# Transposed rows copied by ScalarE, softmax sums from a column of ones, bias tables on GpSimd, later loads, and another order at attention's end

## The diff under test

- Values carry 65 columns a head, the last of them ones, so the value multiply also yields the row sum. The accumulator reads of ScalarE go, and VectorE adds the guard and takes the reciprocal only after the value multiply.
- The row transposes of TensorE go ahead of the value multiply, and ScalarE copies them out.
- VectorE makes the bias tables of the first pair of heads; GpSimd makes the other three ahead of its weight splits (`biases` gets the engine as an argument).
- Fewer fillers (`keep_busy`) at the start. Loads 4 to 7 of queries and keys, the second values and the router wait for the first scores; expert 0's first weights are loaded inside the first batch's steps.
- At attention's end the picked rows are multiplied first and the first slot's rows added behind them, by a multiply with the identity that accumulates. GpSimd computes the skipped rows' numbers ahead of reading the first slot. The loads of expert 1's weights go: the first four behind the arrival of the first slot's rows, the other four ahead of the last six pads.
- Ranks are taken one step earlier. Small parts of the diff (sizes, offsets in SBUF and PSUM, a row index buffer of its own for the last batch) are left out here.

```diff
-            at = ((2 * t + half) * NQ + qi) * HD
-            return vs[n // 3 % 2][:, at:at + HD]
+            at = ((2 * t + half) * NQ + qi) * VD
+            return vs[n // 3 % 2][:, at:at + VD]
         def value_b_of(n, qi):
-            at = 4 * NQ * HD + qi * P
-            return vs[n // 3 % 2][:, at:at + P]
+            at = (4 * NQ + 2 * qi) * VD
+            return vs[n // 3 % 2][:, at:at + 2 * VD]
...
             load_v(0)
-            for m in range(2, RAWS):
+            for m in range(2, 4):
                 load_qk(m)
-            sp.dma_start(router[:].rearrange("p c e -> p (c e)"), w_route).then_inc(router_loaded, 16)
-            load_v(1)
...
+            sp.wait_ge(s_done, 4)
+            for m in range(4, RAWS):
+                load_qk(m)
+            load_v(1)
+            sp.dma_start(router[:].rearrange("p c e -> p (c e)"), w_route).then_inc(router_loaded, 16)
             sp.wait_ge(pad_ready, 1)
             sp.dma_start(table[0:SLOT, :].rearrange("(t p) c -> p t c", p=P), pad[:]).then_inc(zeroed, 16)
-            for j in range(4):
-                load_w(0, j, j)
...
                         load_v(n // 3 + 1)
-                    if b == 1 and n % 3 == 2:
-                        load_w(0, 4 + g // 3, 4 + g // 3)
+                    if b < 2 and g % 3 == 2:
+                        load_w(0, 4 * b + g // 3, 4 * b + g // 3)
...
             batches(sp, body)
+            sp.wait_ge(first_in, 16)
             for j in range(4):
                 load_w(1, j, 8 + j)
             sp.wait_ge(pad_ready, 1)
             sp.wait_ge(ends_done, 1)
-            sp.wait_ge(first_in, 16)
...
                 pad_region(e)
+            for j in range(4, 8):
+                load_w(1, j, 8 + j)
             sp.wait_ge(srow_in, 16)
             for e in range(2, NE):
                 pad_region(e)
-            def expert(e):
-                for j in range(4, 8):
-                    if not (isinstance(e, int) and e == NE - 1):
-                        load_w(e + 1, j, 8 * (e + 1) + j)
-                if not (isinstance(e, int) and e >= NE - 2):
-                    for j in range(4):
-                        load_w(e + 2, j, 8 * (e + 2) + j)
+
             with sp.Fori(0, (NE - 2) // 2) as e2:
                 for u in range(2):
-                    expert(2 * e2 + u)
-            expert(NE - 2)
+                    e = 2 * e2 + u
+                    for j in range(8):
+                        load_w(e + 2, j, 8 * (e + 2) + j)
...
             def body(b):
+                if b == 0:
+                    pool.wait_ge(bias_done, 1)
+                    for pr in range(1, NPAIR):
+                        biases(pool, pr)
                 if b in (0, 2):
...
                 last_low_pool(t)
+            rows_past(NB)
             all_scattered(NB - 1)
             for t in range(NQ // 2):
                 pool.wait_ge(mixed_stored[t], 16 * (NB - 1))
             pool.dma_start(srow[:], table[0:SLOT, :].rearrange("(t p) c -> p t c", p=P)).then_inc(first_in, 16)
-            rows_past(NB)
             scatter(NB, range(NQ))
...
-            def guard_sums(n):
-
-                dve.wait_ge(exp_done, 2 * n + 2)
-                dve.tensor_tensor(rsum[:, n % 2], sums[:, n % RING], guard[:], ALU.add).then_inc(norm_chain, 1)
-
-            def turn_sums(n):
-
+            def o_evac(n, beside=None):
+
+                of, pr, qi = n // ROUNDS, n // 3 % NPAIR, 2 * (n % 3)
+                turned = o_bank[:, 0:4 * VD].rearrange("p (j t d) -> p j t d", j=2, t=2)
+                total = rsum[:, n % 2]
+                dve.wait_ge(pv_done, 2 * n + 2)
+                dve.tensor_scalar(total, turned[:, :, :, HD], 1e-9, None, ALU.add).then_inc(norm_chain, 1)
                 dve.wait_ge(norm_chain, 2 * n + 1)
-                dve.reciprocal(rsum[:, n % 2], rsum[:, n % 2]).then_inc(norm_chain, 1)
-
-            def rows_evac(b, t, n):
-                dve.wait_ge(t_done, n + 1)
-                if n >= 2:
-                    dve.wait_ge(logit_done, 2 * (n - 1))
-                dve.tensor_copy(xTr_last[t % 2].rearrange("p c r -> p (c r)"), t_bank).then_inc(t_free, 1)
-
-            def o_evac(n, beside=None):
-
-                of, pr, qi = n // ROUNDS, n // 3 % NPAIR, 2 * (n % 3)
-                dve.wait_ge(norm_chain, 2 * n + 2)
-                dve.wait_ge(pv_done, 2 * n + 2)
+                dve.reciprocal(total, total).then_inc(norm_chain, 1)
                 if beside:
                     beside()
+                dve.wait_ge(norm_chain, 2 * n + 2)
                 if pr == 0 and of >= 2:
                     dve.wait_ge(scattered[qi // 2], 32 * (of - 1))
                     dve.wait_ge(mixed_stored[qi // 2], 16 * (of - 1))
                 dve.tensor_tensor(xs[of % 2][:, qi:qi + 2, 2 * HD * pr:2 * HD * (pr + 1)]
                                   .rearrange("p j (t d) -> p j t d", t=2),
-                                  o_bank[:, 0:4 * HD].rearrange("p (j t d) -> p j t d", j=2, t=2),
-                                  rsum[:, n % 2].unsqueeze(3).to_broadcast([P, 2, 2, HD]), ALU.mult)\
+                                  turned[:, :, :, 0:HD], total.unsqueeze(3).to_broadcast([P, 2, 2, HD]), ALU.mult)\
                    .then_inc(oev_done, 1)
...
                     if n >= 2:
-                        guard_sums(n - 2)
-                    if b and 1 <= g <= NQ:
-                        rows_evac(b, g - 1, x_number(b, g - 1))
-                    if n >= 2:
-                        turn_sums(n - 2)
                         beside = {CHOOSE: take_logits, RANK: take_ranks}.get(g) if b else None
                         o_evac(n - 2, beside and (lambda: beside(b)))
                     if b and g == CHOOSE:
-                        choose(b, 0)
-                    if b and g == CHOOSE + 1:
-                        choose(b, 1)
-                        choose(b, 2)
+                        for part in range(3):
+                            choose(b, part)
                     if b and g == RANK:
                         gates(b)
-                    if b == 0 and g % 3 == 0 and g // 3 + 1 < NPAIR:
-                        biases(g // 3 + 1)
...
                 act.wait_ge(low_done, s + 1)
-                if s // 2 >= RING:
-                    act.wait_ge(oev_done, s // 2 - RING + 1)
                 for t in range(2):
                     ins = act.activation(prob[s % RING][:, t, columns(s, t)], score[s % RING][:, t, columns(s, t)], ACT.Exp,
-                                         bias=lowest[:, s % RING, t:t + 1], scale=-1.0,
-                                         accum_out=sums[:, s // 2 % RING, s % 2, t:t + 1])
+                                         bias=lowest[:, s % RING, t:t + 1], scale=-1.0)
                 ins.then_inc(exp_done, 1)
...
                     exp_of(2 * n + 1)
+                    if b and 1 <= g <= NQ:
+                        rows_evac(g - 1, x_number(b, g - 1))
                     if b and g == CHOOSE + 1:
...
-            keep_busy(20)
+            keep_busy(8)
...
                         for rows in HALVES:
-                            pe.matmul(o_bank[rows, j * P:(j + 1) * P], pT[:, 2, rows], value_b_of(n, qi),
+                            pe.matmul(o_bank[rows, 2 * j * VD:2 * (j + 1) * VD], pT[:, 2, rows], value_b_of(n, qi),
                                       start=True, stop=True)
                     for t in range(2):
-                        cols = slice(j * P + t * HD, j * P + (t + 1) * HD)
+                        cols = slice((2 * j + t) * VD, (2 * j + t + 1) * VD)
                         for half, rows in enumerate(HALVES):
...
                         prob_transposes(n - 1)
+                    if b and g < NQ:
+                        row_transposes(b, g, x_number(b, g))
                     if n >= 2:
                         values(n - 2, beside)
-                    if b and g < NQ:
-                        row_transposes(b, g, x_number(b, g))
             batches(pe, body)
...
             last_logits(NQ - 1)
-            keep_busy(8)
+            keep_busy(6)
             ranks(NB, parts_last)
-
-            pe.wait_ge(first_in, 16)
-            for c in range(KC):
-                for t in range(2):
-                    at = (2 * c + t) * P
-                    pe.matmul(pair67[:, at:at + P], srow[:, t, c * P:(c + 1) * P], ident[:], is_transpose=True,
-                              start=(at % 512 == 0), stop=(at % 512 == 512 - P), skip_group_check=True)
-            keep_busy(8)
+            keep_busy(6)
+
             for half in range(2):
...
                         for x in (lasth, lastl):
-                            ins = pe.matmul(pair67[:, c * SLOT:(c + 1) * SLOT], x[:, t, c * P:(c + 1) * P], at_spot[:, t],
-                                            start=False, stop=(t == NQ - 1 and x is lastl), skip_group_check=True)
+                            pe.matmul(pair67[:, c * SLOT:(c + 1) * SLOT], x[:, t, c * P:(c + 1) * P], at_spot[:, t],
```

(13 more changed lines are left out.)

## The program it belongs to

```python
scores = scale * np.matmul(q, k.transpose(0, 1, 3, 2))
...
scores = np.where(keep, scores + bias, -1e9)        # keep: 8 global keys, 96 local ones
a = np.exp(scores - scores.max(-1, keepdims=True))
a = a / (a.sum(-1, keepdims=True) + 1e-9)
x = (a @ v), heads side by side                      # [3072, 512]
do_compute = x @ w_skip > 0
e_idx = np.argmax(xc @ w_gate, axis=1)               # xc = x[do_compute], 8 experts
y = gate_w * (np.maximum(xc @ w1[e], 0) @ w2[e])     # 512 -> 1024 -> 512
out[do_compute] = xc + y
return (1 / (1 + exp(-(out @ w_gate2))) * (out @ w_val)) @ w_out   # 512 -> 1536 -> 512
```

## Where the time went without the edit

| stretch of the span, us | TensorE busy | VectorE | ScalarE | GpSimd | granted TensorE clock | DMA share | GB/s |
|---|---|---|---|---|---|---|---|
| 0 to 15 | 8.59 | 5.12 | 1.50 | 5.53 | 1.00 | 0.84 | 306 |
| 15 to 30 | 14.12 | 11.76 | 11.79 | 8.82 | 0.77 | 0.83 | 304 |
| 30 to 60 | 23.98 | 22.92 | 24.30 | 4.91 | 0.89 | 0.62 | 227 |
| 60 to 90 | 30.00 | 20.95 | 23.23 | 2.05 | 1.00 | 0.83 | 311 |
| 90 to 120 | 26.43 | 20.63 | 20.98 | 19.43 | 1.00 | 0.94 | 342 |
| 120 to 150 | 29.57 | 21.52 | 24.55 | 7.91 | 1.00 | 0.82 | 295 |
| 180 to 190 | 4.10 | 7.90 | 0.68 | 1.56 | 0.82 | 0.78 | 274 |
| 190 to 210 | 18.50 | 9.70 | 6.62 | 7.39 | 0.92 | 0.62 | 220 |
| 210 to 340 | 122.63 | 69.46 | 52.42 | 17.51 | 0.96 | 0.72 | 242 |
| 340 to 990 | 639.40 | 429.73 | 307.18 | 109.82 | 1.00 | 0.31 | 96 |

### One profiled run, no edit

The page is one execution under the profiler, slowest core; times in us unless marked ns, Lnnn a source line. Parts: engine busy times, 40 slices in busy tenths (PEclk is TensorE's granted clock), DMA queues, the critical chain, the costliest instruction groups (busy, mean ns, idle before and its releaser), DMA issues.

```text
span 987.3 us, 19338 instructions
## 1 busy us (share of the span) xinstructions
PE 947.1 (96%) x6954; PEld 808.8 (82%) x6955; DVE 638.1 (65%) x1465; ACT 496.0 (50%) x1094; POOL 195.1 (20%) x213
## 2 busy tenths in 40 slices
PE   7799899778999999989999999999999999999998
PEld 6688788768898989867888888888888888888887
DVE  4867676535566356558777768576787747676553
ACT  4788687234454144244444556345455635444443
POOL 3403431501111111302223100223220012322100
PEclk8899999898999999999999999999999999999999
DMA  9588894876777356244112234521212441120343
GB/s 343 174 317 300 308 328 184 307 251 226 247 263 246 127 193 233 87 149 128 64 43 65 64 101 126 201 62 46 64 43 90 134 137 52 58 65 1 86 140 95
DMA packets 60054, 151.80 MB, mean 154 GB/s; under 512 B 5952, under 2 KB 12096, under 8 KB 57920
## 3 DMA queue, kind: packets, MB, share of 16 engines
q1 hardware_dynamic: 53872, 129.58, 39.2%
q0 software_dynamic: 6096, 21.10, 6.1%
HBM read 122.26 MB, written 28.40 MB: 153 GB/s over the span
## 4 chain that ended last, share of the span: by engine, by line
PE 74%; DMA 2%; DVE 1%; issue 1%; SPq 1%; ACT 0%; POOLq 0%; POOL 0%; DVEq 0%
PE bank L1994 33%; PE bank L1718 13%; PE bank L1720 13%; PE bank L1719 13%; PE bank L1984 1%; PE bank L1929 1%; DMA wraw<-in_w_dram 1%; DMA srow<-row_table 0%; PE bank L2047 0%; SPq L569 0%; DMA xq<-mixed 0%; DVE xl L1363 0%; DMA mixed<-rrow,dest 0%; SPq L571 0%; PE bank L2053 0%
## 5 line engine op out<-in xcount | busy, mean ns | idle before, releaser
L1994 PE MATMUL bank<-xh,ws_h 128*128 128x512 f32 x490 | 190.8, 389 | 1.6 <-ACT p L1641 1.6
L1994 PE MATMUL bank<-xh,ws_l 128*128 128x512 f32 x490 | 190.6, 389 | 0.0
L1994 PE MATMUL bank<-xl,ws_h 128*128 128x512 f32 x490 | 190.6, 389 | 0.0
L820 POOL TENSOR_TENSOR p<-p,p 128x512 f32<-128x512 f32 x35 | 46.4, 1325 | 390.9 <-DVE p L1340 390.9
L1718 PE MATMUL bank<-woh,hh 128*128 128x512 f32 x288 | 112.9, 392 | 0.0
L1720 PE MATMUL bank<-woh,hl 128*128 128x512 f32 x288 | 112.2, 390 | 0.0
L1719 PE MATMUL bank<-wol,hh 128*128 128x512 f32 x288 | 112.1, 389 | 0.0
L1994 PEld LDWEIGHTS bank<-xh,ws_h 128*128 128x128 f32 x490 | 92.0, 188 | 21.6 <-ACT p L1641 2.1
L1994 PEld LDWEIGHTS bank<-xh,ws_l 128*128 128x128 f32 x490 | 92.0, 188 | 19.2
L1994 PEld LDWEIGHTS bank<-xl,ws_h 128*128 128x128 f32 x490 | 92.0, 188 | 18.8
L1445 ACT ACTIVATE prob<-score,lowest 128x192 f32<-128x192 f32 (+1 forms) x192 | 82.8, 438 | 18.3 <-DVE lowest L957 18.3
(11 more groups left out here) (277 smaller groups left out, 2057.8 us busy)
## 6 DMA issues: line engine op xcount, KB each, us to landing
wraw<-in_w_dram SPq DMA_DIRECT2D x64, 512.0 KB, 5.1
vs<-in_values_of_dram SPq DMA_DIRECT2D x16, 1152.0 KB, 6.4
graw<-in_w_gated_dram SPq DMA_DIRECT2D x36, 512.0 KB, 3.5
woraw<-in_w_out_dram SPq DMA_DIRECT2D x72, 256.0 KB, 2.7
raw<-in_qk_dram SPq DMA_DIRECT2D x48, 320.0 KB, 6.9
mixed<-xs SPq DMA_DIRECT2D x12, 512.0 KB, 6.5
xq<-mixed SPq DMA_DIRECT2D x12, 512.0 KB, 6.3
out_dram<-ostage SPq DMA_DIRECT2D x22, 256.0 KB, 2.0
```

Source lines behind the costliest of these rows:

```text
L820: pool.tensor_tensor(p7[:], p7[:], p1[:], ALU.add).then_inc(u3_done, 1)
L1994: ins = pe.matmul(bank, w[:, a + k], x[:, q, k], start=(first and k == 0 and i == 0), stop=(k == 1 and i == 2), skip_group_check=not first)
```

## Measured

Run time went down by 1.7%.

The changed kernel took 972.9 us (median of four executions, 969.32 to 976.13; the kernel before in the same comparison 989.76). The ratio is 0.9829, 95% interval 0.981 to 0.9848: 17 us faster. The forecast was 964 us, 955 to 976. The profiled execution was the slowest of the four, 976.13 us, so its trace shows 12.8 us of span gained, and the rest must be looked for in other traces.

What follows compares the result with a forecast made beforehand. TensorE was taken as busy from 210 us on, so only earlier moves and the wait at 224 count. 4 + 6 + 2.5 + 7 + 9 - 1 = 27.5 us, less 2, gave 964 us, 8 in 10 between 955 and 976.

Steps and rivals of the forecast that it cites:

- transfers that crowd together: Whole kernel: 2 us taken off the summed gain, for transfers crowding in a shorter attention, already at over 300 GB/s.
- the orders at attention's end: From attention's end into the first expert: picks first, 7 us, and weight loads after two pads, 9 us; 16 forecast.
- Start: Opening, first scores: twelve fillers fewer, four of eight blocks plus the second values held back give about 4 us.
- Bias tables: Early attention, TensorE's 5.77 us wait: tables made by GpSimd before its splits give 6 us back, with the ramp.
- Attention's steps: Row transposes, 3.7 us idle waiting for VectorE's copies: ScalarE, losing its sum reads, removes most, 2.5 us.
- The wider values: Attention's value multiplies: the column of ones costs 1.5% of them, below 1 us; entered as minus 1.
- The fear that the sum's chain on VectorE would be exposed in each step: Attention: 0.9 us exposed in each of 48 steps; with late weight loads, about 1,000 us; slower had chance 0.02.
- Attention's end: TensorE's 5.7 us wait for the first slot's rows: picks fill it, eight small multiplies follow; 7 us, if clock holds.
- First expert: TensorE's 7.4 us wait for VectorE's low halves: weight loads after two of eight pads give 7 us, plus 2 of ramp.

Runs made afterwards that it cites:

- a second trace: The changed kernel run once more, unedited, against the kernel before: 974.41 us, ratio 0.9854 (0.9829 to 0.9878).
- Both orders at attention's end together: Kernel before with picks first, and expert 1's first four weight loads behind the first slot's rows, last four ahead of six pads: 981.4 us, ratio 0.9922.

## Review

### Why the prediction held in its range, and where its steps failed

The kernel became 17 us faster, and the forecast of 964 us was 9 us too low. Three things bring the time down, each measured by itself in the kernel before. GpSimd no longer holds VectorE's bias scalings for up to 2.36 us each: with three of the four bias tables made by GpSimd alone the kernel took 983.56 us against 989.4, ratio 0.9946. The second expert's weights are loaded ahead of most pads: that alone gave 983.46 us, ratio 0.9937, and it takes away a 7.4 us wait of TensorE. The column of ones with ScalarE's row copies alone gave 984.8 us, ratio 0.995. Those three are the main cause of the outcome. Two things give part of it back, for which the forecast had only 2 us ("transfers that crowd together"): TensorE's stalls at fixed places in its program, and slots' rows that now come late. That the time still lies in the range owes something to luck, as the misses have opposite signs: attention's steps gave some 3 us more than forecast, and the orders at attention's end 8 us less.

- **Start, forecast 4 us from twelve fillers fewer and half of the opening loads held back.** The term's size was right at the first step and its reason in part wrong. The first step ends 4.1 us earlier. The cut of the fillers has no part in it: with 20 fillers put back into the changed kernel the first step ended at 19.6 us, against 19.1 and 20.0 in two traces with 8. The scores do begin at 7.1 instead of 10.4 us, but then stall 4.1 us instead of 3.5. They stall at the same number of TensorE's program in both kernels, its 120th recorded instruction, and go on when a 16 KB block of instructions has come in: it was in at 11.25 us where it was 13.38, and the scores went on at 12.62 where it was 14.64. The five traces with the opening loads held back go on at 12.4 to 12.6 us, with 8 fillers or 20, and the six without at 14.2 to 14.9. What helps is the held-back loads, which let that block in sooner. Alone, the cut of the fillers and the moved loads made the whole kernel only 0.2% faster (987.52 us).
- **Bias tables, forecast 6 us from making them on GpSimd, ahead of its weight splits.** Right, with 5 us measured. VectorE's 128-column scaling took 2.36 us beside GpSimd's 2.44 us subtract and ended with it, and 0.22 us away from it. The Trainium skill says in "SBUF — State Buffer", section "SBUF: two separate sides", that a GpSimd instruction and a VectorE instruction in a 2-port mode, or with two inputs in SBUF, share one port pair, an exclusive lock that the one which starts first holds for its whole length; the trace agrees, by GpSimd's earlier start (28.91 us, VectorE's 29.07) and the common end at 31.4 us. That the scaling runs in such a mode is not shown here. Loading expert 0's weights later cured the same stall: with only the fillers cut and those loads moved, the third step's copy came at 24.57 us, where it was 35.02. So this term and the start's are not separate gains.
- **Attention's steps, forecast 2.5 us from ScalarE copying the transposed rows, less 1 us for the wider values.** Mis-sized. The forecast counted only waits, since TensorE showed busy otherwise. Alone this part gave over 4 us. One of the two larger waits for a row copy went (1.47 us), and eight steps of the second batch fell from 27.41 to 25.96 us, though TensorE had been shown as busy there almost throughout: a multiply's record overlaps its neighbours', so busy time can hide slack. The ranks' two steps took 0.8 us more in that batch. The rest of the 4 us was not traced step by step. The wider values cost next to nothing: three plain steps took 7.64 us in the changed kernel and 7.59 before, which over 48 steps comes to some 0.8 us (an estimate), as forecast. The fear that the sum's chain on VectorE would be exposed in each step did not come true, as those steps show.
- **What attention gives back, not in the sum but for the 2 us taken off.** The lead over the kernel before falls from 11.4 us at the ninth of the 48 steps to 5.6 us at the last. Two stalls of 2.3 us inside score multiplies that wait for nothing, each with some 3.5 us at about half clock behind it (granted clock 0.57 from 88 to 92 us), cost 4 us each. They came back in a second trace at the same instructions; when twelve more filler multiplies at the start shifted TensorE's program, both steps fell to 3.02 us and the kernel took 968.28 us instead of 974.41. TensorE is out of instructions there: 25 of the 26 waits without a named cause (0.65 us or more, in attention) of the eleven traces stand at the 120th recorded instruction or a multiple of 256 behind it, give or take one, and each ends 1.3 to 1.6 us after a 16 KB block of instructions has come in. The DMA engines are 98% busy at these two stalls; why just these blocks come late is not shown, as the trace has no record of when they were asked for. The forecast had seen such a stall in the first scores and took it for a matter of the start alone. The smaller part is the ranks one step earlier, where TensorE waits 0.9 us three times behind the expert choice; undone, that step pair takes 6.22 instead of 6.84 us, but the whole kernel 973.51 us, which is no difference that can be told.
- **Attention's end, forecast 7 us from multiplying the picked rows first.** The experts do start sooner after attention, by 5.5 us (20.7 us behind the last step, 26.2 before). The term missed that the route table then becomes the limit: it is ready at 186.8 us, TensorE's queue reads two entries of it into registers until 189.2 us, and the first expert multiply comes at 190.2, though the row halves were ready at 188.1. And alone this order is worth nothing (989.83 us, ratio 0.9995), because TensorE then waits longer for VectorE's low halves, which stand behind the splits of the second expert's weights, and those weights do not come sooner: the wait grew from 7.4 to 10.5 us, and the stretch at half clock around it from 10.2 to 13.7 us.
- **First expert, forecast 9 us from loading the second expert's last weights ahead of six of the eight pads.** The removal was right, and its price was left out. The wait and its slow ramp went: the lead grew by 6.8 us from the first expert multiply to the end of the first slot. But six pads now end later, GpSimd's scatter of the first slot waits for all pads, and the next slot's rows are read only behind it. The scatter was issued at 221.1 us, though its first half was ready from 213.6 us:

```profile
221.11 1.01 POOL L809 DMA_INDIRECT mixed<-rrow,dest  x1 [20.98 <-issue]
...
232.34 1.97 PE L1916 MATMUL bank<-ident,srow 128*128 128x128 f32 x8 [4.19 <-DMA srow<-row_table]
```

  TensorE waits 4.2 us there, and with the ramp 5.3 us of the lead are lost. Both orders at attention's end together, without the rest, gave 981.4 us, ratio 0.9922: 8 us where the forecast had 16. This is the largest miss of the sum.

Open: what makes one block of instructions late and the next not, and why a wait of 1.8 us leaves the clock alone in one trace (1.78 us at 111.83 us, kernel before) and is followed by half clock in another (1.90 us at 105.59 us, fillers and loads changed alone). Nor is it known how the stalls divide between executions: four of the changed kernel spread over 6.8 us, and so did others of the kernel before (seventeen over 7.2 us).

### What to carry to other kernels

When transfers are put in a new order, follow each displaced one to whoever waits for it: here six small pads moved behind four loads cost 5 of the 12 us won. Where two parts of a change remove the same stall, count it once. Before a tail is shortened, look for the next chain that ends just behind it: the picks alone gained nothing, and some 2 us (981.4 against 983.46, not clear of noise) once the weights came sooner too.

### What the runs showed of the hardware

Unexpected: in attention, which is one long piece of program without loops, TensorE stalls by 0.7 to 4.8 us at places where it waits for nothing, and the place follows the instruction count. These places lie 256 recorded instructions apart, 16 KB blocks of instructions come in over the same DMA engines that carry the data, and TensorE goes on 1.3 to 1.6 us after the block is in (12.62 after 11.25 us, 87.69 after 86.24, 129.55 after 128.23). Twelve filler multiplies more made this kernel 6 us faster (974.41 to 968.28 us), and fewer loads at the start let the first such block in 2.1 us sooner. Such a stall also costs the clock behind it: 2.3 us of idling were followed by 4 us at a granted clock of 0.57, near the 1.2 GHz level. The Trainium skill states in "Advanced Engine Details and Errata", section "Clock Domains", that the array's clock is gated to 1.2 GHz when idle, and the rows from 84 to 92 us agree. A wait that the profile puts down to nothing ("issue") inside a run of like instructions is thus worth a look at the instruction queue: count the instructions from one such stall to the next.
